# Both dense expert layers as seven chained products, with weight maxima spread by DMA

## The edit

Layer 2 of experts 1 to 7 is also done as seven products, each of 12 matmuls of 128x256. The hidden values of a block are kept in float32 quarters (A11, A12, A21, A22), GpSimd makes four sums of them (S1 to S4), and ScalarE and VectorE cut seven operands in high and low halves. Each product is added to the accumulator on its own, times the gate. The second weight matrix, like the first, is cut in seven pieces with four sums on GpSimd. The accumulator has two slots of one block, and rows go to DRAM and come back for each expert. The maximum of the weights over partitions goes by a DMA of 128 numbers to DRAM and a second that reads them back into every partition. Raw weights are loaded in two halves of 1 MB, each when the pieces before it are cut, and the weight jobs have new slots. Matmuls of layer 1 are the same, in another order.

```diff
-            return [(n, k, 7, "A", e + 1, 0, 0), (n + 1, k + 7, 4, "A", e + 1, 1, 3),
-                    (n + 2, k + 11, 4, "B", e, 0, 5), (n + 3, k + 15, 4, "B", e, 1, 7)]
+            return [(n, k, 7, "A", e + 1, 0, 1), (n + 1, k + 7, 7, "A", e + 1, 1, 11),
+                    (n + 2, k + 14, 4, "B", e, 0, 21), (n + 3, k + 18, 4, "B", e, 1, 28)]
...
+        HI_AT = {7: {3: (0,), 4: (1, 2), 6: (3,), 7: (4,), 8: (5,), 9: (6,)}, 4: {3: (0,), 4: (1,), 6: (2, 3)}}
+        LO_AT = {7: {4: (0, 1), 5: (2,), 7: (3,), 8: (4,), 9: (5, 6)}, 4: {4: (0, 1), 6: (2, 3)}}
+        HALF_FREE = {7: (9, 9), 4: (4, 6)}
...
-        ORDER = {0: (1, 5), 1: (2, 6), 2: (3, 7), 3: (4,)}
+        ORDER = {0: (1, 5), 1: (6, 2), 2: (7, 3), 3: (4,)}
+        ORDER2 = {0: (1, 2), 1: (6, 5), 2: (7, 3), 3: (4,)}
...
+            def spread_most(n):
+                sp.wait_ge(wmax_done, n + 1)
+                sp.dma_start(most_dram, wg[:, WP]).then_inc(most_out, 16)
+                sp.wait_ge(most_out, 16 * (n - 1))
+                sp.dma_start(most[:, :], most_dram.partition_broadcast(128)).then_inc(most_in, 16)
...
+            def token_sums(n, odd):
+                a11, a12, a22 = (sum_of(name, odd) for name in ("A11", "A12", "A22"))
+                s1, s3 = sum_of("S1", odd), sum_of("S3", odd)
...
+                pool.tensor_tensor(s1, a22, s3, ALU.add)\
...
+                pool.tensor_tensor(s3, a11, s3, ALU.subtract)\
...
+                pool.tensor_tensor(a11, a11, s1, ALU.subtract)\
...
+                pool.tensor_tensor(a12, a12, a11, ALU.add)\
...
+            def product2(e, blk, ub, q, slot):
...
+                pe.wait_ge(part_lo, 7 * n + HQ_TURN[name])
+                for c in range(4):
+                    for sh, sw in ((0, 0), (0, 1), (1, 0)):
+                        last = pe.matmul(o, hq[:, HQ[name], sh, 128 * c:128 * c + 128], wq2[slot][:, k, sw, c, :],
+                                         start=(m == 0 and q in (1, 2)), stop=(m == 11), skip_group_check=True)
...
+            def low(n, name, odd):
+                dve.wait_ge(part_hi, 7 * n + HQ_TURN[name])
+                dve.scalar_tensor_tensor(out=hq[:, HQ[name], 1, :], in0=sum_of(name, odd), scalar=1.0, in1=hq[:, HQ[name], 0, :],
+                                         op0=ALU.mult, op1=ALU.subtract).then_inc(part_lo, 1)
...
+            def add_product(c, par, blk, q):
...
+                dve.scalar_tensor_tensor(out=to, in0=Y2[q], scalar=wt[:, j:j + 1], in1=to, op0=ALU.mult, op1=ALU.add)\
+                   .then_inc(q_read, 1)
...
+                act.dma_start(x1_v[(blk - 1) % NB], acc[:, 1 - odd, :, :]).then_inc(acc_out[1 - odd], 16)
...
+                act.dma_start(acc[:, 1 - odd, :, :], x1_v[(blk + 1) % NB]).then_inc(acc_in[1 - odd], 16)
```

More of the change, by code:

```diff
@@ L142, in moe_attention_kernel @@
         kvst = take(2 * 2 * 128).rearrange("p (x s c) -> p x s c", x=2, s=2)
+        xq = take(2 * S).rearrange("p (u n) -> p u n", u=2)
         assert at[0] <= O_RAW
@@ L392, in moe_attention_kernel, with quarter, sum_of, row_turn @@
         H2_PS = ps[:, 1:5, :].rearrange("p (h b) (s k n) -> p h b s k n", h=2, s=2, k=2)
[L394 to L399, removed]
+        def quarter(m, at):
+            half, f = at
+            n = 512 if m == 0 else 256
+            return rawq[m][:, half, :, n * f:n * f + n]
+        SUM_C11, SUM_C22, SUM_C12, SUM_A21, SUM_S1 = (0, 1), (2, 3), 4, 5, 6
+        SUM_OF = {"S1": (6, 6), "S3": (5, 5), "S2": (0, 1), "S4": (4, 4), "A22": (2, 3), "A11": (0, 1), "A12": (4, 4)}
+        def sum_of(name, odd):
+            return sums[:, SUM_OF[name][odd], :]
+        def row_turn(j):
+            return 7 * (NB * (E - 2) + j // BT) + (6, 7)[j % BT]
         X_SUM = {3: 0, 0: 1, 2: 2, 1: 3}
@@ L444, in load_v, with load_half @@
                     sp.dma_start(vone[rows, u, MID + x, DH * x:DH * x + DH], v_v[i, rows, MID, :]).then_inc(v_in[u], 16)
-            def load_raw(n, pieces, src):
+            def load_half(half, pieces, src):
                 if due(pieces):
                     sp.wait_ge(wlo_done, pieces)
-                sp.dma_start(raw.rearrange("p (c f) -> p c f", c=src.shape[1]), src).then_inc(raw_in, 16)
+                c = src.shape[1]
+                rows = slice(half * c // 2, (half + 1) * c // 2)
+                sp.dma_start(raw.rearrange("p (c f) -> p c f", c=c)[:, rows, :], src[:, rows, :]).then_inc(raw_in[half], 16)
             def load_values(half):
@@ L462, in _ @@
             load_v(1, 1)
-            load_raw(0, 0, w1a_v[0])
+            for half in range(2):
+                load_half(half, 0, w1a_v[0])
             load_values(1)
@@ L476, in _ @@
                 later_pairs(i, i % 2)
-            load_raw(1, WP, w2a_v[0])
+            for half in range(2):
+                load_half(half, WP, w2a_v[0])
             sp.wait_ge(xsplit_done, 2 * (PAIRS - 1))
@@ L485, in _, with load_job @@
                 sp.dma_start(xs_v[:, :, 1024 + 256 * s:1280 + 256 * s], odd[:, :, 1, s, 256:512]).then_inc(xs_out, 16)
[L487 removed]
+            def load_job(job, half, left):
                 n, k, pieces, kind, we, m, b0 = job
[L489 to L496 removed]
@@ L498, in store_x1 @@
[L498 to L501, removed]
+                load_half(half, k - left, ((w1a_v, w2a_v) if kind == "A" else (w1b_v, w2b_v))[m][we])
+            def spread_most(n):
[3 more added lines that the diff above has]
+                sp.dma_start(most[:, :], most_dram.partition_broadcast(128)).then_inc(most_in, 16)
@@ L507, in weights @@
-            def weights(c, first, last):
-                for par in range(2):
[L509 to L530, removed]
@@ L532, in _, with load_first, moves @@
-            experts(sp, weights)
-            store_x1(12, NT)
+            def load_first(m):
+                if m == 0:
+                    for u in range(2):
+                        sp.wait_ge(stage_out[u], 16 * WP * (E - 1))
+                    sp.wait_ge(q_done, 7 * NB * (E - 2))
+                if m == 3:
+                    sp.wait_ge(first_in, 16 * 3)
+                sp.dma_start(ring[:, 0, m, :], wsplit_dram[0, :, m, :]).then_inc(w2_in if m == 3 else first_in, 16)
+            def moves(c, first, last):
+                for par in range(2):
+                    e = 2 * c + par
+                    final = last and par == 1
+                    for blk in range(NB):
+                        for k in range(STEPS):
+                            for i, job in enumerate(jobs(e, final)):
+                                at = STEPS * blk + k - job[6]
+                                if at == 1:
+                                    spread_most(job[0])
+                                if job[3] == "B":
+                                    for g in LO_AT[4].get(at, ()):
+                                        store_split(job, g)
+                                following = job_after(e, final, i)
+                                for half in range(2):
+                                    if following and at == HALF_FREE[job[2]][half]:
+                                        load_job(following, half, HALF_LEFT[job[2]] * (1 - half))
+                            if final and k == 2 and 4 <= blk < 8:
+                                load_first(blk - 4)
@@ L534, in _ @@
+            for half in range(2):
+                load_job(jobs(0, False)[0], half, 0)
+            experts(sp, moves)
+            sp.wait_ge(q_read, 7 * NB * (E - 1))
+            sp.dma_start(x1_v[NB - 1], acc[:, 1, :, :]).then_inc(acc_out[1], 16)
             for u in range(2):
@@ L540, in _ @@
             sp.wait_ge(table_ready, 2)
-            sp.wait_ge(x1_out, 16 * NT)
+            for u in range(2):
+                sp.wait_ge(acc_out[u], 16 * NB * E // 2)
             load_expert(RING - 1)
@@ L647, in x_sums, with weight_sums @@
                     pool.tensor_tensor(a[:, dst, :, :], a[:, p, :, :], a[:, q, :, :], op).then_inc(xs_sum, 1)
[L649 to L654, removed]
+            def weight_sums(e, m, k, some):
+                done = 4 * (2 * (e - 1) + m)
+                for i in some:
+                    dst, p, q, op = QSUMS[m][i]
                     if i != 1:
@@ L665, in jobs_of @@
                     e = 2 * c_ + par
-                    todo = jobs(e, last and par == 1)
-                    if first and par == 0:
-                        order = sorted([(STEPS * b0 + (3 if b0 == 0 else 1), "job", m) for m, (*_, b0) in enumerate(todo)] +
-                                       [(SK0 + 4 * r + 0.5, "sum", r) for r in range(8)] +
-                                       [(q, "xsum", q) for q in range(12)] +
-                                       [(STEPS * 4 + 3 + (0.6, 0.7, 1.6, 1.7)[i], "wsum", i) for i in range(4)])
-                        for _, what, m in order:
-                            if what == "job":
-                                across(wm[:, :], wg[:, :], RMAX, wmax_done, todo[m][0] + 1, wall_done)
-                            elif what == "xsum":
```

(173 more changed lines are left out.)

454 lines of the change are left out of this document (255 added, 199 removed).

## The program it belongs to

```python
# q, k, v: (4, 8, 576, 64); x: (2304, 512), the output of the attention
N, D, E, F = (2304, 512, 8, 1024)
P = sinkhorn(exp(x @ w_gate))               # (N, E), 8 rounds
out = np.zeros((N, D), dtype=np.float32)
for e in range(E):
    h = np.maximum(x @ w1[e], 0.0)          # w1: (E, D, F)
    ye = h @ w2[e]                          # w2: (E, F, D)
    out += P[:, e:e + 1] * ye
# then moe2: row norms of out, a softmax over 8 expert embeddings / tau, the row's best expert alone:
# gate * (relu(x @ w1b[e]) @ w2b[e])
```

## The kernel as it stood

| | before |
|---|---|
| median of 3 runs | 2025.34 us (2024.07 to 2025.68) |
| the profiled execution | 2024.73 us, span 2022.7 us |
| TensorE busy | 1977.6 us (98%) |
| VectorE busy | 1208.6 us (60%) |
| ScalarE busy | 729.2 us (36%) |
| GpSimd busy | 298.0 us (15%) |
| chain that ended last | TensorE 89% of the span; layer 2 (L896) 34%, layer 1 (L869) 29% |

### Profiler output for the unedited kernel

How to read it: one execution, slowest core, us unless ns; L and a number is a source line. 1 busy time by engine, 2 the same in 40 slices (tenths; PEclk the granted TensorE clock), 3 DMA queues, 4 the chain that set the end, 5 groups by cost and what they waited for, 6 DMA issues and landing times.

```text
span 2022.7 us, 46297 instructions
## 1 busy us (share of the span) xinstructions
PE 1977.6 (98%) x19498; PEld 1436.0 (71%) x19498; DVE 1208.6 (60%) x1733; ACT 729.2 (36%) x1214; POOL 298.0 (15%) x261
## 2 busy tenths in 40 slices
PE   7999998999999999999999999999999999899998
PEld 6888865667777777767677777677777776577675
DVE  6888866657566555655565565566555555644433
ACT  5666433323333333332333333333333333222221
POOL 0663435202001100200020020002000000221110
PEclk9999999999999999999999999999999999899999
DMA  7233221032333234234322433432245541731700
GB/s 211 62 71 71 96 97 59 24 121 77 112 127 139 80 118 159 90 112 137 122 97 84 165 108 121 139 121 97 82 167 175 219 166 69 301 129 37 285 19 8
DMA packets 122187, 236.39 MB, mean 117 GB/s; under 512 B 62326, under 2 KB 64758, under 8 KB 120704
## 3 DMA queue, kind: packets, MB, share of 16 engines
q1 hardware_dynamic: 107712, 161.46, 23.2%
q10 hardware_dynamic: 10272, 62.53, 9.1%
q0 software_dynamic: 4000, 9.45, 1.4%
HBM read 183.99 MB, written 53.08 MB: 117 GB/s over the span
## 4 chain that ended last, share of the span: by engine, by line
PE 89%; issue 3%; POOL 2%; DVE 2%; DMA 1%; SPq 1%; ACT 1%; POOLq 0%; DVEq 0%
PE ps L896 34%; PE ps L869 29%; PE ps L1062 6%; PE ps L1046 4%; PE ps L773 3%; PE ps L788 3%; PE ps L1048 2%; PE ps L832 2%; PE ps L752 2%; POOL arena L647 1%; POOL arena L641 1%; PE ps L761 1%; DMA arena<-in_moe_w_dram 1%; DMA arena<-in_k_dram 1%; PE ps L737 1%
## 5 line engine op out<-in xcount | busy, mean ns | idle before, releaser
L896 PE MATMUL ps<-arena 128*128 128x512 f16 x3456 | 794.2, 379 | 8.4 <-DVE arena L1573 8.4
L869 PEld LDWEIGHTS ps<-arena 128*128 128x128 f16 x10584 | 613.7, 98 | 62.7 <-issue 2.6
L869 PE MATMUL ps<-arena 128*128 128x128 f16 x10584 | 634.0, 219 | 2.7 <-issue 2.1
L896 PEld LDWEIGHTS ps<-arena 128*128 128x128 f16 x3456 | 328.5, 98 | 350.9 <-DVE arena L1573 8.9
L1199 ACT ACTIVATE arena<-arena 128x512 f16<-128x512 f32 x189 | 119.1, 630 | 505.1 <-DVE arena L1580 505.1
L1467 DVE SCALAR_TENSOR_TENSOR arena<-arena,wsc 128x1024 f16<-128x1024 f32 x145 | 191.6, 1344 | 65.5 <-ACT arena L1126 62.0
L1580 DVE SCALAR_TENSOR_TENSOR arena<-ps,arena 128x512 f32<-128x512 f32 x189 | 130.6, 691 | 142.0 <-PE ps L869 141.8
L581 POOL PARTITION_ALL_REDUCE wm<-wg x32 | 13.0, 408 | 1119.3 <-DVE wg L1444 954.6
L1586 DVE SCALAR_TENSOR_TENSOR arena<-arena 128x512 f16<-128x512 f32 x189 | 134.4, 724 | 51.3 <-ACT arena L1199 46.8
L1444 DVE TENSOR_REDUCE wg<-arena 128x1 f32<-128x1024 f32 x128 | 147.1, 1210 | 29.8 <-DMA arena<-in_moe_w_dram 25.1
L1191 ACT ACTIVATE arena<-ps 128x512 f32<-128x512 f32 x189 | 110.0, 591 | 139.6 <-PE ps L869 139.6
(11 more groups left out here) (219 smaller groups left out, 1899.7 us busy)
## 6 DMA issues: line engine op xcount, KB each, us to landing
arena<-in_moe_w_dram SPq DMA_DIRECT2D x32, 2048.0 KB, 9.2
arena<-x_sums ACTq DMA_DIRECT2D x63, 896.0 KB, 4.9
split_weights<-arena SPq DMA_DIRECT2D x64, 512.0 KB, 3.2
arena<-split_weights SPq DMA_DIRECT2D x8, 4096.0 KB
arena<-in_q_dram SPq DMA_DIRECT2D x16, 288.0 KB, 3.6
arena<-in_k_dram SPq DMA_DIRECT2D x16, 288.0 KB, 3.9
arena<-in_v_dram SPq DMA_DIRECT2D x2, 2304.0 KB, 12.8
x_sums<-arena ACTq DMA_DIRECT2D x3, 1536.0 KB, 5.3
```

The source lines that it names most:

```text
L869: last = pe.matmul(o[:, 128 * a:128 * a + 128], wq[slot][:, k, sw, c, 128 * a:128 * a + 128], xb[:, blk % 3, at:at + 128], start=(a == 0 a ...
L896: last = pe.matmul(ps[:, Y_PS + tt, :], hbuf[:, odd, sh, tt, f, :], w2[slot][:, sw, D * f:D * f + D], start=(f == 0 and (sh, sw) == (0, 0) ...
```

## Timing with the edit

The kernel now needs 15.8% more time.

| | before | after |
|---|---|---|
| median | 2025.06 us (4 runs) | 2344.12 us (2340.64 to 2347.41, 4 runs) |
| ratio | | 1.1576, 95% interval 1.1556 to 1.1596 |
| profiled span | 2022.7 us | 2345.6 us |
| mean granted clock of TensorE | 0.989 | 0.941 |

What follows compares the result with a forecast made beforehand. TensorE was taken to set the time, busy 197.9 of 200 us. From 2025 us, 72 came off for the products, and 10 for raw loads and 6 for first and last blocks were added: 1969 us, range 1946 to 2005.

Steps and rivals of the forecast that it cites:

- The step that failed: Maxima leave GpSimd; as no wait of TensorE hung there, the move is worth nothing by itself.
- 1.3 us for each of the four token sums: GpSimd's sums per block: S2, the third, ready about 6.5 us after layer 1's last product; TensorE wants it after some 9.
- both times from the old trace: VectorE's added work of about 4 us a block, counted with low halves at 0.73 us and weight pieces at 1.35 us.
- 1.15 and 72: Layer 2 of experts 1 to 7: fewer matmul columns save 1.15 us a block, 72 us for 63 blocks.
- The forecast's 20.0 us for a block before: TensorE's time for one block before the change, from 480 layer 2 matmuls, ten blocks, in the 200 us stretch.
- the 82% forecast: VectorE's load after the change: 15.5 us busy of 18.8 in a block.
- The 10 us charged for the raw loads: Raw weight loads, issued just before VectorE wants their first half: about 1.5 us for each expert, 10 us in the sum.
- the 6 us for the first and the last block: Layer 2's first and last blocks have nothing to hide the chain of sums behind: about 6 us together.
- the strongest way to the other side: VectorE's in-order list meets late weights and sums; TensorE waits 1.6 us in 63 blocks, 101 us, near 2070; slower: 0.15.
- the sum: The forecast total: 2025 - 72 + 10 + 6 = 1969 us.

## Looking back

### Why the prediction was wrong

The forecast was 1969 us, 56 us faster; the kernel took 2344 us, 319 us slower.

**The main cause: the wait for the weight maximum.** The step that failed said that the maxima leave GpSimd, that no wait of TensorE hung on them there, and that the move is therefore worth nothing by itself. That treated the replacement as free. The reader of the maximum on VectorE, before and after, over the whole execution:

```profile
L1453 DVE TENSOR_REDUCE wsc<-wm 128x1 f32<-128x4 f32 x32 | 4.8, 149 | 0.2
L1607 DVE TENSOR_REDUCE wsc<-most_all 128x1 f32<-128x128 f32 x30 | 8.6, 286 | 182.8 <-DMA most_all<-most 182.8
```

Before, it had 0.2 us of idle time before it in 32 times. After, it waited 182.8 us in 30 times, 6.1 us each, because a write of 512 bytes to DRAM and the read back took 8.2 and 4.4 us (medians of the 30, issue to issue and issue to reader), and VectorE reached the reader 6.6 us (median) after the maximum was ready. VectorE works through a fixed list, so the low halves and joins behind that reader stood as well. Behind 28 of the 30 waits TensorE ran dry for 2.5 to 7.4 us (the other two came before the first seven products of layer 2), and after one such gap, of 5.71 us, it resumed at 1.2 GHz instead of 2.4 (granted clock 1.00 before the gap and 0.51 in the 5 us after it). With the maximum over partitions left out, and so no DMA and no wait, the kernel took 2158.1 us: 186 us less. With GpSimd's weight and token sums cut to a few columns in both kernels, the same step was worth 224 us (2212.4 to 1988.3). The page "DMA: Bandwidth & Descriptors" of the Trainium skill (Anatomy of one DMA) gives a fixed cost of about 2.0 us for a DMA, on a path that GpSimd issues; the 8.2 and 4.4 us measured here for DMAs of the sync engine decide.

**The second cause: GpSimd's sums.** The forecast took 1.3 us for each of the four token sums of a block and had the third ready 2.5 us before TensorE wants it. The size was nearly right (1.29 to 1.67 us each), but two things were left out. Weight sums of 2.83 us stand ahead of the token sums in GpSimd's list. And a VectorE operation beside a GpSimd sum is longer. Low halves and weight pieces, first in the changed kernel, then with no maximum across partitions and the sums cut short:

```profile
L1741 DVE SCALAR_TENSOR_TENSOR arena<-arena 128x512 f16<-128x512 f32 x441 | 382.5, 879 | 248.9 <-ACT arena L1324 248.1
L1621 DVE SCALAR_TENSOR_TENSOR arena<-arena,wsc 128x1024 f16<-128x1024 f32 x166 | 262.7, 1612 | 2.4 <-ACT arena L1229 1.6
```

```profile
L1739 DVE SCALAR_TENSOR_TENSOR arena<-arena 128x512 f16<-128x512 f32 x441 | 298.7, 689 | 162.4 <-ACT arena L1324 161.7
L1619 DVE SCALAR_TENSOR_TENSOR arena<-arena,wsc 128x1024 f16<-128x1024 f32 x166 | 208.5, 1279 | 20.2 <-ACT arena L1229 11.7
```

Operations that read PSUM (477 and 478 ns) and the reductions (1210 and 1211 ns) did not change. Within the changed kernel's trace the low halves fall in two groups: 314 during which no GpSimd instruction ran took 685 ns on average and none over 694, and the 127 others took 1359 ns and up to 2718. The forecast had taken both times from the old trace (733 and 1352 ns), where GpSimd was busy only 12 of 200 us; it is 65 of 200 after the change. "SBUF — State Buffer" of the Trainium skill (Who interferes with whom) says that a VectorE instruction with two SBUF inputs contends with a GpSimd instruction that reads SBUF, and that one with a single SBUF input outside the 2-port modes, or a reduction, does not: these four pairs of times agree. Cutting the sums short won 132 us with the wait in place and 170 us without it. By the busy times above VectorE had 138 us less to do in these two operations; how the gain divides between that and the order of GpSimd's list was not measured.

The two together are 356 us (2344.1 to 1988.3), more than the 319 us lost. The parts do not simply add: 186 and 132 are 318, and 38 us more come back only when both are gone, so part of each is hidden by the other. With the sums cut short and the DMAs kept, the reader waited 225.7 us in the 30 times, in place of 182.8: VectorE came to it 6.2 us after the maximum was ready in place of 6.6, and the copies were there after 13.7 us in place of 12.5 (medians).

**What was right.** The products save what the forecast said. From the start of one group of layer 2's matmuls to the same group of the next block, in the kernel before:

```profile
904.31 2.75 PE L896 MATMUL ps<-arena 128*128 128x512 f16 x12
...
924.05 2.75 PE L896 MATMUL ps<-arena 128*128 128x512 f16 x12
```

and with no maximum across partitions and the sums cut short:

```profile
863.01 1.47 PE L994 MATMUL ps<-arena 128*128 128x256 f16 x12
...
881.56 1.47 PE L994 MATMUL ps<-arena 128*128 128x256 f16 x12
```

That is 19.74 us a block against 18.55 (3.5 times 2.68 us for 48 matmuls of 128x128, and 3.5 times 2.62 us for 24 of 128x256, from the start of one group to the start of the next): 1.19 us, or 75 us for 63 blocks, where 1.15 and 72 had been forecast. The forecast's 20.0 us for a block before was a little long. With both causes out of the way, by these same two edits, the kernel took 1988.3 us, 36 us faster than before; where the rest of the 75 went was not separated. That run leaves out sums that the result needs, so it bounds what the products can win and is no kernel to use. VectorE is not short of time: 76% busy in that run, below the 82% forecast. The 10 us charged for the raw loads were not seen: VectorE's maxima waited 25.0 us for them in the changed kernel and 25.1 before. No run separates the 6 us for the first and the last block. What was called the strongest way to the other side, late weights and late sums in VectorE's list, is what happened, but its price of 1.6 us a block was too small (2344 is 375 us beyond the sum, 6.0 us a block), it did not name the wait for the maximum, and its chance of 0.15 was too low.

**The clock** is a consequence that made each gap dearer: after that gap of 5.71 us 24 matmuls took 5.22 us instead of 2.78. The mean granted clock fell from 0.989 to 0.941; at two levels that is (1 - 0.941) x 2 x 2345.6 = 277 us at 1.2 GHz, against 44 us before, and 56 us (0.986 of 1988.6) with both causes gone. What that cost in time was not measured by itself.

**Going back to GpSimd** for the maximum alone would not have mended it. With the maximum across partitions on GpSimd again and all else as changed, the kernel took 2298.9 us, 141 us above the run with no maximum across partitions: the all-reduce of 0.4 us stood between two standstills of some 6 and 7 us, now with token sums behind it. The first of the two is in the kernel before as well: of its 32 all-reduces seven came right behind a sum in GpSimd's list, and four of these began 5.9 to 6.2 us after the maxima were there; the other 28 began within 0.25 us. But VectorE came to the reader at least 2 us after each of them had ended, and GpSimd had little else to do, so it cost nothing.

### What to carry to other kernels

When a step moves from one engine to a DMA, its new latency is a term of the sum, even if the old step was free: write down when the result is asked for, when it lands, and what stands behind the reader in that engine's list. An engine that is idle is a cheap place for slow work only while it stays idle; once operands of the critical path go through it, everything in its list, and every operation it slows beside it, is on the path too. A run that swaps one cost for another says little: leave the disputed part out altogether, in a two by two table with its rival.

### What the runs showed that had not been expected

- A DMA of 128 numbers of 4 bytes from 128 partitions to DRAM took 7.2 to 13.3 us until the next instruction could go, median 8.2 us; 1 MB of raw weights landed in 7.4 us (median). Why so small a write takes as long was not tried.
- With the maxima on GpSimd, an all-reduce over partitions, 0.39 us by its own row, kept GpSimd from other work for nearly 14 us.
- With the weight sums short, token sums over 16 instead of 512 columns won another 101 us (2089.3 to 1988.3) without the maximum across partitions and 107 us (2233.3 to 2126.4) with it on GpSimd, though the forecast had these sums on time.
